# A fused attention and two-stage expert kernel: when the next expert's weights are split and loaded

## The chip, the cores and the metric

The kernel runs on one core of a Trainium2 chip. The metric is the device time of one execution in microseconds.

## The reference

Attention between 512 tokens and 32 state rows in each of 8 x 8 heads of width 64 gives 8 x 544 = 4352 rows of 512. A dense two-matrix layer of width 2048 follows, and then a layer of 8 experts of which each row takes one. That last layer is what the change is about:

```python
logits = x @ w_gate
e_idx = np.argmax(logits, axis=1)
...
for e in range(E):
    mask = e_idx == e
    if not mask.any():
        continue
    h = np.maximum(x[mask] @ w1[e], 0.0)
    ye = h @ w2[e]
    out[mask] = gate_w[mask, None] * eom[mask, e, None] * ye
```

w1 is 512 x 1024 and w2 is 1024 x 512 for each expert. Worked out from the reference's inputs, the experts take 512, 544, 1551, 567, 58, 544, 0 and 576 rows.

## The kernel before

The dense part fills the time until about 695 us. Its rows are scattered to a bucket for each expert in DRAM, each one padded to tiles of 128 rows. The rows above make 4, 5, 13, 5, 1, 5, 0 and 5 tiles, 38 in all, called T0 to T37 here. A table (lines 1447 to 1528) says for each tile at which row its bucket lies, whether the weights of the next expert are to be split in it (T_SPLIT), whether those of the one after it are to be loaded (T_LOAD), and which. Each engine runs `body(t)` for each tile, the first four written out and the others in a loop of four, and reads the table into registers with `entry`.

Each float32 matrix product is done as three fp32r products of high and low parts (line 37). So every operand is split: ScalarE copies the high part (`split_hi`, line 1071, four pieces of 128x1024 for each matrix), VectorE subtracts it for the low part (`split_lo`, line 478). Raw weights lie in `raw1` (w1) and `raw2` (w2), 2048 KB each, with one buffer for each. The split weights lie in `we`, in two slots, one for the expert at work and the other for the next one.

A tile goes through these steps. SyncE loads its rows (`load_rows`, line 567) and its gates, 2 KB (`load_gate`, line 578). VectorE turns them (`turn_rows`), ScalarE makes the high part (`rows_hi`, line 1096), VectorE the low part (`rows_lo`, line 1416). TensorE does 24 matmuls (`first`, line 900) into two banks, halves of 512 columns. ScalarE's relu empties them into `expert_hid` (line 1140). SyncE writes the two halves to `hidden` in DRAM (line 601) and fetches them back in turned strips (line 609). VectorE turns these (`turn_hidden`), ScalarE and VectorE split them (`hidden_hi`, `hidden_lo`), and TensorE does the 24 matmuls of `second` (line 917) two tiles later: its order is first(t), second(t-2), first(t+1), second(t-1). VectorE scales the result by the gate (`put_out`, three tiles later) and GpSimd scatters it.

ScalarE's body of a tile, in order: rows_hi(t+1), relu(t) in two halves, hidden_hi(t-1), then, if the tile before had T_SPLIT, the load of the next but one w1 (`load_w1`, line 1116, which waits until the w1 split is complete on VectorE), the split of w2, and the load of w2 (`load_w2`, which waits for VectorE too). If this tile has T_SPLIT, the split of w1 ends the body. T_SPLIT stands in the third tile of an expert (position 2), or in its last tile where it has fewer; T_LOAD is the same mark where an expert is left to load. ScalarE's queue is in order, so what a body does last holds up the rows of the next one.

SyncE's body: write both halves of the hidden tile, load the rows of t+3, load the gates of t, wait for the written halves (one semaphore, `hid_written`, counts both), fetch the hidden strips. relu's first half waits until both halves of the tile before are written.

Of the kernel before, what the change touches and what calls it, by code (L numbers as in the profile page):

```python
# [39 lines left out]
def emit_kernel(nc, x_rows, x_t_dram, keys, w_in, w_out, gates, w1, w2, out):  # L40
# [4 lines left out]
    E = w1.shape[0]  # L45
# [144 lines left out]
    def sc(name, shape, dtype=F32):  # L190
        n = 4
        for d in shape[1:]:
            n *= d
        scratch[0] += -(-n // 32) * 32
        assert scratch[0] <= late_at + 8192
        return at(name, scratch[0] - -(-n // 32) * 32, shape, dtype)

    T_ROW, T_LIVE, T_FINAL, T_ORD, T_SPLIT, T_LOAD, T_NEXT, T_SLOT, T_OTHER, T_FIRST, T_N = range(11)
# [20 lines left out]
    t_pos = sc("t_pos", [P, MT])  # L219
    t_ord = sc("t_ord", [P, MT])  # L220
    t_chg = sc("t_chg", [P, MT])
# [54 lines left out]
    def sem(name):  # L276
        if name not in sems:
            sems[name] = nc.alloc_semaphore(name)
        return sems[name]
# [58 lines left out]
    def is_b(b, n):  # L338
        return isinstance(b, int) and b == n
# [42 lines left out]
    def wait(eng, s, value):  # L382

        if isinstance(value, int) and value <= 0:
            return
        eng.wait_ge(sem(s), value)
# [33 lines left out]
    HALVES = F // BANK  # L420
# [21 lines left out]
    def entry(eng, t, column, max_val=1):  # L442

        return eng.value_load(table[0:1, column, bass.ds(t.n, 1)], min_val=0, max_val=max_val)  # L444
# [27 lines left out]
    def piece(n, i, part):  # L472
        return part * WPART + n * KD * F + i * PIECE
# [20 lines left out]
    def _(sp):  # L494
# [68 lines left out]
        def tile_rows(t):  # L563
            r = 0 if t.first else entry(sp, t, T_ROW, E * CAP)
            return buckets[bass.ds(r, P), :]

        def load_rows(t):
            place = t.slot % 2
            of_tile = tile_rows(t)

            if not (t.first or is_b(t.n, 1)):
                wait(sp, "xg_turned", t.n - 1)
            for j in range(STRIPS):
                sp.dma_start(xg[NS * j:NS * j + NS, place, :, :],  # L574
                             of_tile[:, P * j:P * j + P].rearrange("(s t) c -> t s c", t=NS)
                             ).then_inc(sem(f"xg_loaded{place}"), 16)

        def load_gate(t):
            of_tile = tile_rows(t)
            wait(sp, "out_ready", t.n - (RING - 1))  # L580
            sp.dma_start(gate_s[:, t.slot, :], of_tile[:, DM:ROW]).then_inc(sem(f"gate_loaded{t.slot}"), 16)
# [7 lines left out]
        e = sp.value_load(table[0:1, T_NEXT, MT:MT + 1], min_val=0, max_val=E - 1)  # L589
# [4 lines left out]
        def body(t):  # L594
            place = t.slot % 2

            if not (t.first or is_b(t.n, 1)):
                wait(sp, "hid_moved", 16 * STRIPS * (t.n - 1))
            for h in range(HALVES):
                wait(sp, "act_ready", HALVES * t.n + h + 1)  # L600
                sp.dma_start(hidden[place, :, h * BANK:h * BANK + BANK], expert_hid[:, h * BANK:h * BANK + BANK]
                             ).then_inc(sem("hid_written"), 16)
            if not (isinstance(t.n, int) and t.n + 3 >= MT):
                load_rows(t.plus(3))
            load_gate(t)
            wait(sp, "hid_written", 16 * HALVES * (t.n + 1))
            wait(sp, "hid_turned", HALVES * t.n)
            for j in range(STRIPS):
                sp.dma_start(hid_mv[NS * j:NS * j + NS, :, :, :],
                             hidden[place].rearrange("(s t) (h q c) -> q t h s c", t=NS, h=HALVES, c=P)[j]  # L610
                             ).then_inc(sem("hid_moved"), 16)

        def all_loaded(t):

            tiles = min(t.n + 4, MT)
            for s in range(2):
                sp.wait_ge(sem(f"xg_loaded{s}"), 16 * STRIPS * ((tiles - s + 1) // 2))
            sp.wait_ge(sem("hid_moved"), 16 * STRIPS * (t.n + 1))
            for s in range(RING):
                sp.wait_ge(sem(f"gate_loaded{s}"), 16 * ((t.n + 1 - s + RING - 1) // RING))  # L620
# [329 lines left out]
    def _(act):  # L950
# [120 lines left out]
        def split_hi(w, n, w_at, pieces=range(PIECES)):  # L1071

            wait(act, f"raw{w + 1}_loaded", 16 * (n + 1))
            raw = (raw1, raw2)[w]
            for i in pieces:
                act.activation(we[:, bass.ds(w_at + piece(w, i, HI), PIECE)], raw[:, i * PIECE:(i + 1) * PIECE],  # L1076
                               ACT.Copy).then_inc(sem(f"w{w + 1}_hi"), 1)
# [18 lines left out]
        def rows_hi(t):  # L1096
            slot = t.slot
            wait(act, "xg_turned", t.n + 1)

            wait(act, "hid2_ps", HALVES * (t.n - 1) if not t.first else 0)  # L1100
            act.activation(xg_t[HI][:, slot % 2, :, :], xg_raw[:, slot % 2, :, :], ACT.Copy
                           ).then_inc(sem("xg_t_hi"), 1)
# [6 lines left out]
        def hidden_hi(t):  # L1109
            slot = t.slot  # L1110
            for h in range(HALVES):
                wait(act, "hid_turned", HALVES * t.n + h + 1)
                act.activation(act_t[HI][:, slot % 2, h * 4:h * 4 + 4, :], act_raw[:, slot % 2, h * 4:h * 4 + 4, :],  # L1113
                               ACT.Copy).then_inc(sem("act_t_hi"), 1)

        def load_w1(e, n):

            wait(act, "w1_ready", n)
            act.dma_start(raw1[:], w1[bass.ds(e, 1)].rearrange("o p k f -> p (o k f)")
                          ).then_inc(sem("raw1_loaded"), 16)  # L1120

        def load_w2(e, n):

            wait(act, "w2_ready", n)
            act.dma_start(raw2[:], w2[bass.ds(e, 1)].rearrange("o p j d -> p (o j d)")
                          ).then_inc(sem("raw2_loaded"), 16)

        def body(t):

            if not t.last:  # L1130
                rows_hi(t.plus(1))
            split1 = entry(act, t, T_SPLIT)
            if not t.first:
                split2 = entry(act, t.plus(-1), T_SPLIT)
            for h in range(HALVES):
                wait(act, "hid2_ps", HALVES * t.n + h + 1)

                if h == 0:
                    wait(act, "hid_written", 16 * HALVES * t.n)
                act.activation(expert_hid[:, h * BANK:h * BANK + BANK], hid2_banks[t.slot % 2][:, h, :], ACT.Relu  # L1140
                               ).then_inc(sem("act_ready"), 1)
            if not t.first:
                hidden_hi(t.plus(-1))
                if is_b(t.n, 1):
                    load_w2(entry(act, Tile(0, MT), T_NEXT, E - 1), 1)


                before_it = t.plus(-1)
                with act.If(split2 > 0):
                    n = entry(act, before_it, T_ORD, E - 1) + 1  # L1150
                    other = entry(act, before_it, T_OTHER, WSLOT)
                    first_tile = entry(act, before_it, T_FIRST, MT)
                    load = entry(act, before_it, T_LOAD)
                    e = entry(act, before_it, T_NEXT, E - 1)
                    with act.If(load > 0):
                        load_w1(e, n + 1)

                    if not is_b(t.n, 1):
                        wait(act, "y2_ps", first_tile)
                    split_hi(1, n, other)  # L1160
                    with act.If(load > 0):
                        load_w2(e, n + 1)
            with act.If(split1 > 0):
                n = entry(act, t, T_ORD, E - 1) + 1
                other = entry(act, t, T_OTHER, WSLOT)
                wait(act, "hid2_ps", HALVES * t.n)
                split_hi(0, n, other)

        loops(act, body, hidden_hi)


    @blk.vector
    def _(dve):
# [261 lines left out]
        def chain(i):  # L1435

            steps[0] += 1
            i.then_inc(sem("table_step"), 1)
            dve.wait_ge(sem("table_step"), steps[0])
# [4 lines left out]
        def b3l(v, n, m):  # L1444
# [58 lines left out]
        chain(dve.tensor_copy(table[:, T_ORD, 0:MT], t_ord[:]))  # L1503

        chain(dve.tensor_tensor(t_chg[:, 0:MT - 1], t_ord[:, 1:MT], t_ord[:, 0:MT - 1], ALU.subtract))
        chain(dve.scalar_tensor_tensor(out=t_chg[:], in0=t_pos[:], scalar=2.0, in1=t_chg[:],
                                       op0=ALU.is_lt, op1=ALU.mult))
        chain(dve.scalar_tensor_tensor(out=t_chg[:], in0=t_pos[:], scalar=2.0, in1=t_chg[:],
                                       op0=ALU.is_equal, op1=ALU.add))

        chain(dve.scalar_tensor_tensor(out=t_start[:], in0=t_left[:], scalar=-1.0, in1=t_chg[:],
# [131 lines left out]
```

## Time and profile before

| | us |
|---|---|
| median of 3 runs | 1172.2 |
| lowest and highest | 1169.95, 1597.25 |
| the profiled execution | 1167.76 |
| its span, first to last instruction | 1166.0 |

The profile is of one execution. Its engines are PE (TensorE matmuls), PEld (weight loads), DVE (VectorE), ACT (ScalarE), POOL (GpSimd) and SP (SyncE); a q behind the name is the engine's own queue, where DMAs are issued. Matmuls are pipelined, so the mean duration of one in a row is longer than the distance of two starts. Idle time in brackets stands before an instruction, with what ended it.

### The profile page before, as it was taken

The page shows a single profiled execution, that of the slowest core. Times are in us where ns is not written, and L with a number is a line of the kernel's source. Part 1 is how long each engine was busy: PE and PEld are TensorE (multiplying, and loading weights), DVE is VectorE, ACT ScalarE, POOL GpSimd, SP SyncE. Part 2 cuts the span into 40 slices and gives each one's busy share as a digit, 9 for nine tenths or more (in the row PEclk, how much of TensorE's full clock was granted, in tenths as well). Part 3 has the DMA queues.
Part 4 walks back from the last instruction along what each step waited for, and adds up shares of the span by engine and source line. Part 5 has one row for each costly group of instructions (what it writes and reads, how often), then busy time and mean ns, then how long its engine had stood idle before and what let it go on. Part 6 is the DMA issues. An engine that isn't in the chain of part 4 may idle for free.

```text
span 1166.0 us, 20895 instructions
## 1 busy us (share of the span) xinstructions
PE 1127.7 (97%) x6358; PEld 886.0 (76%) x6359; DVE 639.4 (55%) x1247; ACT 466.8 (40%) x780; POOL 76.8 (7%) x96
## 2 busy tenths in 40 slices
PE   9999999999999999999999988989999999979995
PEld 7777777777777777777778977777888888858884
DVE  6675654655646556556564347557464435556632
ACT  4554434443444444434544351435342223344420
POOL 0000100101001001010010110010011010100000
PEclk9999999999999999999999989999999999989998
DMA  9210110101001100110020275677675444856442
GB/s 375 80 37 10 64 37 37 40 34 74 37 1 73 37 37 37 37 73 1 1 109 1 79 258 182 205 274 228 191 261 169 146 144 128 284 161 208 156 140 63
DMA packets 98783, 131.36 MB, mean 113 GB/s; under 512 B 13967, under 2 KB 75023, under 8 KB 94352
## 3 DMA queue, kind: packets, MB, share of 16 engines
q1 hardware_dynamic: 91360, 89.35, 23.7%
q10 hardware_dynamic: 1584, 23.07, 5.5%
q0 software_dynamic: 5760, 17.90, 4.0%
q8 instruction: 47, 0.77, 0.3%
q14 instruction: 32, 0.26, 0.1%
HBM read 85.86 MB, written 45.47 MB: 113 GB/s over the span
## 4 chain that ended last, share of the span: by engine, by line
PE 85%; DVE 4%; issue 3%; DMA 2%; SPq 2%; ACTq 2%; ACT 1%; DVEq 0%; POOL 0%; POOLq 0%
PE y_ps L855 33%; PE h_ps L837 15%; PE y_ps L928 13%; PE y_ps L912 7%; PE h_ps L912 6%; PE a_ps L812 2%; PE h_ps L827 2%; DMA hid_mv<-hidden 1%; ACTq L444 1%; DVE we L483 1%; PE a_ps L715 1%; PE a_ps L796 1%; PE a_ps L776 1%; DMA hidden<-expert_hid 1%; SPq L574 1%
## 5 line engine op out<-in xcount | busy, mean ns | idle before, releaser
L855 PE MATMUL y_ps<-w_out_hi,hid_hi 128*128 128x512 f32 x544 | 218.6, 402 | 0.0
L855 PE MATMUL y_ps<-w_out_lo,hid_hi 128*128 128x512 f32 x544 | 213.0, 392 | 0.0
L855 PE MATMUL y_ps<-w_out_hi,hid_lo 128*128 128x512 f32 x544 | 212.6, 391 | 0.0
L928 PE MATMUL y_ps<-we,act_t_hi 128*128 (+1 forms) x608 | 187.9, 390 | 4.4 <-issue 2.6
L1365 DVE SCALAR_TENSOR_TENSOR hid<-hid,h_ps 128x512 f32<-128x512 f32 (+1 forms) x144 | 94.4, 656 | 168.2 <-ACT hid L1035 168.2
L837 PE MATMUL h_ps<-att_hi,mix 128*128 128x512 f32 x512 | 184.5, 403 | 0.1
L1035 ACT ACTIVATE hid<-h_ps,three 128x512 f32<-128x512 f32 (+1 forms) x144 | 95.4, 662 | 177.4 <-PE h_ps L837 154.0
L855 PEld LDWEIGHTS y_ps<-w_out_hi,hid_hi 128*128 128x128 f32 x544 | 102.1, 188 | 51.1 <-issue 30.4
L928 PEld LDWEIGHTS y_ps<-we,act_t_hi 128*128 128x128 f32 x608 | 113.9, 188 | 30.3 <-issue 6.1
L1374 DVE TENSOR_TENSOR hid_lo<-hid,hid_hi 128x512 fp32r<-128x512 f32 (+1 forms) x144 | 94.8, 658 | 70.5 <-ACT hid_hi L1043 70.0
L1552 DVE STREAM_TRANSPOSE act_raw<-hid_mv 128x512 f32<-128x512 f32 x76 | 49.5, 690 | 132.7 <-DMA hid_mv<-hidden 131.3
L855 PEld LDWEIGHTS y_ps<-w_out_hi,hid_lo 128*128 128x128 f32 x544 | 102.2, 188 | 23.2
L928 PE MATMUL y_ps<-we,act_t_lo 128*128 (+1 forms) x304 | 118.6, 390 | 0.0
L855 PEld LDWEIGHTS y_ps<-w_out_lo,hid_hi 128*128 128x128 f32 x544 | 102.3, 188 | 20.0
L837 PEld LDWEIGHTS h_ps<-att_hi,mix 128*128 128x128 f32 x512 | 96.1, 188 | 27.8 <-issue 7.0
L1043 ACT ACTIVATE hid_hi<-hid 128x512 fp32r<-128x512 f32 (+1 forms) x144 | 87.4, 607 | 66.8 <-DVE hid L1365 66.8
L912 PE MATMUL h_ps<-we,xg_t_hi 128*128 (+1 forms) x304 | 97.1, 401 | 8.6 <-DVE we L483 7.6
L912 PE MATMUL y_ps<-we,xg_t_hi 128*128 x304 | 96.9, 400 | 8.4 <-DVE xg_t_lo L1419 8.4
L837 PE MATMUL h_ps<-att_lo,mix 128*128 128x512 f32 x256 | 99.9, 390 | 0.0
L483 DVE TENSOR_TENSOR we<-raw,we 128x1024 f32 (+1 forms) x55 | 63.9, 1220 | 30.4 <-ACT we L1076 30.3
L1113 ACT ACTIVATE act_t_hi<-act_raw 128x512 fp32r<-128x512 f32 x76 | 45.5, 630 | 76.5 <-DVE act_raw L1552 76.5
L912 PEld LDWEIGHTS h_ps<-we,xg_t_hi 128*128 128x128 f32 x304 | 57.8, 191 | 23.0 <-issue 9.8
(216 smaller groups left out, 1410.9 us busy)
## 6 DMA issues: line engine op xcount, KB each, us to landing
raw<-in_w ACTq DMA_DIRECT2D x11, 2048.0 KB, 8.4
hidden<-expert_hid SPq DMA_DIRECT2D x76, 256.0 KB
hid_mv<-hidden SPq DMA_DIRECT2D x152, 128.0 KB, 2.9
xg<-buckets SPq DMA_DIRECT2D x164, 64.0 KB, 1.9
xb<-in_x_rows SPq DMA_DIRECT2D x8, 1024.0 KB, 4.9
x_t<-in_x_t SPq DMA_DIRECT2D x7, 1024.0 KB, 5.0
buckets<-pad_row SPq DMA_DIRECT2D x8, 774.0 KB, 8.5
raw<-in_w SPq DMA_DIRECT2D x3, 2048.0 KB, 8.1
```

Source lines behind the costliest of these rows:

```text
L483: ins = eng.tensor_tensor(we[:, bass.ds(w_at + piece(w, i, LO), PIECE)], raw[:, i * PIECE:(i + 1) * PIECE], we[:, bass.ds(w_at + piece(w, ...
L812: i = pe.matmul(mix_bank(a, n, g)[NS * q:NS * q + NS, :], keys_of(a)[D * g:D * g + D, q, :], w_in_raw[D * g:D * g + D, q, mix_columns(n)], ...
L837: i = pe.matmul(h_ps[:, j % 2, 0:cols], mix[:, m % SLOTS, g, n % GO, wp, :], (att1_hi, att1_lo)[tp][:, g, 0:cols], start=(g == 0 and k == ...
L855: i = pe.matmul(y_ps[:, t, :], (hid_hi, hid_lo)[hp][:, hid_at(b, j), t * P:(t + 1) * P], w_out_s[wp][:, j, :], start=(j == 0 and m == 0), ...
L912: i = pe.matmul(hid2_banks[slot % 2][:, h, :], xg_t[xp][:, slot % 2, k, :], we[:, bass.ds(w_at + (wp * WPART + k * F + h * BANK), BANK)], ...
L928: i = pe.matmul(y2_ps[:, slot % 2, :], act_t[hp][:, slot % 2, f, :], we[:, bass.ds(w_at + (wp * WPART + KD * F + f * DM), DM)], start=(f = ...
L1035: act.activation(hid[:, hid_at(b, j), 0:cols], h_ps[:, j % 2, 0:cols], ACT.Relu, bias=three).then_inc(sem("relu_ready"), 1)
L1043: act.activation(hid_hi[:, hid_at(b, j), 0:cols], hid[:, hid_at(b, j), 0:cols], ACT.Copy).then_inc(sem("hid_hi_ready"), 1)
L1113: act.activation(act_t[HI][:, slot % 2, h * 4:h * 4 + 4, :], act_raw[:, slot % 2, h * 4:h * 4 + 4, :], ACT.Copy).then_inc(sem("act_t_hi"), 1)
L1365: dve.scalar_tensor_tensor(out=hid[:, hid_at(b, j), 0:cols], in0=hid[:, hid_at(b, j), 0:cols], scalar=6.0, in1=h_ps[:, j % 2, 0:cols], op0 ...
L1374: dve.tensor_tensor(hid_lo[:, hid_at(b, j), 0:cols], hid[:, hid_at(b, j), 0:cols], hid_hi[:, hid_at(b, j), 0:cols].bitcast(F32), ALU.subtr ...
L1552: dve.transpose(act_raw[:, slot % 2, h * 4:h * 4 + 4, :].rearrange("p f t -> p (f t)"), hid_mv[:, h, :, :].rearrange("p s (k f) -> p k s f ...
```

## The change

The split of the next expert's w1 stands in the second tile of an expert (position 1) and not in the third, and that of w2 one tile later, as before. The load of the next but one w1 stands behind the w1 split in the same body, and no longer ahead of the w2 split of the following tile. Each half of the hidden tile has its own semaphore, and each half of relu waits for its own. The gates are loaded behind the fetch of the hidden strips.

```diff
--- before.py
+++ after.py
@@ -599,16 +599,17 @@
             for h in range(HALVES):
                 wait(sp, "act_ready", HALVES * t.n + h + 1)
                 sp.dma_start(hidden[place, :, h * BANK:h * BANK + BANK], expert_hid[:, h * BANK:h * BANK + BANK]
-                             ).then_inc(sem("hid_written"), 16)
+                             ).then_inc(sem(f"hid_written{h}"), 16)
             if not (isinstance(t.n, int) and t.n + 3 >= MT):
                 load_rows(t.plus(3))
-            load_gate(t)
-            wait(sp, "hid_written", 16 * HALVES * (t.n + 1))
+            for h in range(HALVES):
+                wait(sp, f"hid_written{h}", 16 * (t.n + 1))
             wait(sp, "hid_turned", HALVES * t.n)
             for j in range(STRIPS):
                 sp.dma_start(hid_mv[NS * j:NS * j + NS, :, :, :],
                              hidden[place].rearrange("(s t) (h q c) -> q t h s c", t=NS, h=HALVES, c=P)[j]
                              ).then_inc(sem("hid_moved"), 16)
+            load_gate(t)
 
         def all_loaded(t):
 
@@ -1135,8 +1136,7 @@
             for h in range(HALVES):
                 wait(act, "hid2_ps", HALVES * t.n + h + 1)
 
-                if h == 0:
-                    wait(act, "hid_written", 16 * HALVES * t.n)
+                wait(act, f"hid_written{h}", 16 * t.n)
                 act.activation(expert_hid[:, h * BANK:h * BANK + BANK], hid2_banks[t.slot % 2][:, h, :], ACT.Relu
                                ).then_inc(sem("act_ready"), 1)
             if not t.first:
@@ -1152,8 +1152,6 @@
                     first_tile = entry(act, before_it, T_FIRST, MT)
                     load = entry(act, before_it, T_LOAD)
                     e = entry(act, before_it, T_NEXT, E - 1)
-                    with act.If(load > 0):
-                        load_w1(e, n + 1)
 
                     if not is_b(t.n, 1):
                         wait(act, "y2_ps", first_tile)
@@ -1163,8 +1161,12 @@
             with act.If(split1 > 0):
                 n = entry(act, t, T_ORD, E - 1) + 1
                 other = entry(act, t, T_OTHER, WSLOT)
+                load = entry(act, t, T_LOAD)
+                e = entry(act, t, T_NEXT, E - 1)
                 wait(act, "hid2_ps", HALVES * t.n)
                 split_hi(0, n, other)
+                with act.If(load > 0):
+                    load_w1(e, n + 1)
 
         loops(act, body, hidden_hi)
 
@@ -1503,9 +1505,9 @@
         chain(dve.tensor_copy(table[:, T_ORD, 0:MT], t_ord[:]))
 
         chain(dve.tensor_tensor(t_chg[:, 0:MT - 1], t_ord[:, 1:MT], t_ord[:, 0:MT - 1], ALU.subtract))
-        chain(dve.scalar_tensor_tensor(out=t_chg[:], in0=t_pos[:], scalar=2.0, in1=t_chg[:],
+        chain(dve.scalar_tensor_tensor(out=t_chg[:], in0=t_pos[:], scalar=1.0, in1=t_chg[:],
                                        op0=ALU.is_lt, op1=ALU.mult))
-        chain(dve.scalar_tensor_tensor(out=t_chg[:], in0=t_pos[:], scalar=2.0, in1=t_chg[:],
+        chain(dve.scalar_tensor_tensor(out=t_chg[:], in0=t_pos[:], scalar=1.0, in1=t_chg[:],
                                        op0=ALU.is_equal, op1=ALU.add))
 
         chain(dve.scalar_tensor_tensor(out=t_start[:], in0=t_left[:], scalar=-1.0, in1=t_chg[:],
```

## Rows read from the trace of the kernel before

**Rows 1.** The page, part 1: busy time of each engine.

```profile
PE 1127.7 (97%) x6358; PEld 886.0 (76%) x6359; DVE 639.4 (55%) x1247; ACT 466.8 (40%) x780; POOL 76.8 (7%) x96
```

**Rows 2.** Stretches: busy PE, PEld, DVE, ACT, POOL; granted clock; DMA share; GB/s.

```profile
760.00:780.00 20.00, 16.96 (x74) 13.43 (x73) 10.63 (x18) 6.72 (x12) 1.94 (x2) 1.00 0.86 293
...
880.00:900.00 20.00, 20.00 (x88) 16.37 (x88) 10.96 (x20) 7.21 (x12) 1.94 (x2) 1.00 0.55 167
...
1020.00:1040.00 20.00, 12.36 (x47) 9.73 (x46) 12.18 (x17) 7.87 (x11) 0.97 (x1) 0.83 0.29 92
```

**Rows 3.** The chain that ended last: start us, us, what (24 matmuls each).

```profile
717.80 7.41 PE y_ps L912 x24
...
817.18 5.48 PE y_ps L928 x24
...
822.65 5.59 PE h_ps L912 x24
...
1029.13 7.49 PE h_ps L912 x24
```

**Rows 4.** TensorE in order of time: start, us; in brackets idle before, releaser.

```profile
717.80 0.73 PE L912 MATMUL y_ps<-we,xg_t_hi 128*128 x2 [3.28 <-DVE xg_t_lo L1419]
...
743.84 0.74 PE L928 MATMUL y_ps<-we,act_t_hi 128*128 x2 [1.46 <-DVE act_t_lo L1559]
...
750.42 0.72 PE L912 MATMUL h_ps<-we,xg_t_hi 128*128 x2 [0.83 <-DVE xg_t_lo L1419]
...
764.74 0.73 PE L912 MATMUL y_ps<-we,xg_t_hi 128*128 x2 [3.04 <-DVE xg_t_lo L1419]
...
811.34 0.72 PE L912 MATMUL y_ps<-we,xg_t_hi 128*128 x2 [2.05 <-DVE xg_t_lo L1419]
...
1029.13 1.22 PE L912 MATMUL h_ps<-we,xg_t_hi 128*128 x2 [7.64 <-DVE we L483]
...
1149.63 0.73 PE L928 MATMUL y_ps<-we,act_t_hi 128*128 x2 [2.64 <-issue]
```

**Rows 5.** ScalarE and its DMA queue (ACTq) in order of time.

```profile
729.88 0.39 ACTq L1125 DMA_DIRECT2D raw<-in_w  x1
...
741.26 1.22 ACT L1113 ACTIVATE act_t_hi<-act_raw 128x512 fp32r<-128x512 f32 x2 [8.02 <-DVE act_raw L1552]
...
743.35 3.90 ACT L1076 ACTIVATE we<-raw 128x1024 f32 x4 [0.86 <-issue]
...
751.55 1.23 ACT L1113 ACTIVATE act_t_hi<-act_raw 128x512 fp32r<-128x512 f32 x2 [2.81 <-DVE act_raw L1552]
...
756.34 3.91 ACT L1076 ACTIVATE we<-raw 128x1024 f32 x4 [3.56 <-issue]
...
762.38 0.34 ACTq L1125 DMA_DIRECT2D raw<-in_w  x1
...
763.15 0.63 ACT L1101 ACTIVATE xg_t_hi<-xg_raw 128x512 fp32r<-128x512 f32 x1 [2.91 <-DVE we L483]
...
1004.54 0.34 ACTq L1125 DMA_DIRECT2D raw<-in_w  x1
...
1020.68 1.22 ACT L1113 ACTIVATE act_t_hi<-act_raw 128x512 fp32r<-128x512 f32 x2 [4.01 <-DVE act_raw L1552]
...
1022.92 3.90 ACT L1076 ACTIVATE we<-raw 128x1024 f32 x4 [1.02 <-issue]
```

**Rows 6.** VectorE in order of time.

```profile
763.81 0.69 DVE L1419 TENSOR_TENSOR xg_t_lo<-xg_raw,xg_t_hi 128x512 fp32r<-128x512 f32 x1 [1.60 <-ACT xg_t_hi L1101]
```

**Rows 7.** SyncE's DMA queue in order of time.

```profile
1007.18 0.83 SPq L601 DMA_DIRECT2D hidden<-expert_hid  x2
...
1015.11 2.56 SPq L609 DMA_DIRECT2D hid_mv<-hidden  x4
...
1137.95 1.91 SPq L574 DMA_DIRECT2D xg<-buckets  x4
...
1141.43 2.56 SPq L609 DMA_DIRECT2D hid_mv<-hidden  x4
```

## The prediction

> **What bounds the kernel now.** I read the page's busy times first, then the stretches, then the idle time ahead of TensorE's matmuls, and last the queues of ScalarE and SyncE around each idle stretch. TensorE is busy for 1127.7 of 1166.0 us [rows 1]. In the expert stage it is at 20.00 of 20 us in an ordinary stretch, at the full clock of 2.4 GHz, and at 12.36 of 20 with a mean grant of 0.83 in the one that holds the worst gap [rows 2]. So only gaps count. A tile costs TensorE 5.59 us in `first` and 5.48 us in `second` [rows 3], 11.05 together with the rounding of the trace.
>
> The gaps [rows 4]: 3.28 us ahead of T1, 1.46 ahead of second(T1), 0.83 ahead of T4, 3.04 ahead of T5, 2.05 ahead of T9, 7.64 ahead of T28, 2.64 ahead of the last `second`. The first one stands behind the planner's table, which keeps its length. After the one of 7.64 the 24 matmuls took 7.49 us against 5.6, 1.9 us more [rows 3], while the clock's grant fell. What the change can touch is 1.46 + 0.83 + 3.04 + 2.05 + 7.64 + 1.9 + 2.64 = 19.6 us, 1.7% of the time. The reader should see from this that a gain of over 2% is out of reach, and that a loss of that size needs new gaps.
>
> Two of these gaps end when VectorE has made the next rows' low parts, which stand behind ScalarE's split of the second weights. ScalarE splits from 756.34, issues the w2 load at 762.38, since it waits for VectorE's half of the split, and only then turns to the next tile's rows at 763.15 [rows 5]. VectorE follows at 763.81 [rows 6] and TensorE at 764.74. The gap of 7.64 is expert 4's single tile T27: the split of expert 5's w1 starts on ScalarE at 1022.92, and TensorE starts 6.2 us after it, at 1029.13. The split was late because hidden_hi of T26 started at 1020.68 [rows 5], since the hidden tile was fetched from 1015.11 only, 7.9 us after its write was issued at 1007.18, beside the w2 load of 1004.54 [rows 5, 7].
>
> **The change, step by step.** The tiles are 38: T0-3, 4-8, 9-21, 22-26, 27, 28-32, 33-37. Before, the w1 splits fall in T2, T6, T11, T24, T27, T30. After, in T1, T5, T10, T23, T27, T29. The work in pieces is the same. Three things are new in the order on ScalarE.
>
> (a) *The split moves, and the w1 load moves into its body.* After hidden_hi the body took 0.9 to 1.0 us to the split (743.35 after 741.26 + 1.22; 1022.92 after 1020.68 + 1.22) [rows 5]. Two more table entries at some 0.5 us each make it 2.0. From the split's start to the w1's readiness are 6.2 us, and a load behind it lets the next rows start 6.8 us after the split's start (763.15 less 756.34) [rows 5]. Before, the rows followed the w1 split at once, after 3.9 us. So a body with a w1 split gets 1.0 + 2.9 = 3.9 us longer, and the following one, which loses the issue and its branch, 0.6 shorter (split 3.0 after hidden_hi instead of 3.6).
>
> T1: the w2 load is issued at 729.88 [rows 5], right behind hidden_hi(T0). With 0.4 for it and 2.0 for the entries the split starts at 732.3 and ends with w1 ready at 738.5; rows_hi(T3) starts at 739.3, rows_lo(T3) ends at 740.7, and TensorE, done with second(T0) at 736.6, starts T3 at 740.9: a new gap of 4.3 us. This is the dearest item: rows_hi(T3) is queued behind the split, and relu(T2) behind rows_hi.
> T2: relu 740.8 to 741.9, hidden_hi(T1) to 743.1, w2 split at 746.1, w2 load at 752.1, rows_hi(T4) at 752.9, TensorE starts T4 at 754.5 against 750.42 [rows 4]: 4.1 late. second(T1) needs no wait, so 1.46 is saved in this.
> T3 to T5: no split in T3 and T4. The write of T3 (755.0) meets the w2 load of 752.1; from write to fetch I take the 7.9 us of [rows 7], so the fetch goes at 762.9 and nobody waits for it. TensorE goes on without a gap: T5 starts at 754.5 + 11.1 = 765.6 against 764.74. The 3.04 is gone: 0.9 late.
> T5 and T6: hidden_hi(T4) ends at 777.2, the split of w1 starts at 779.2, rows_hi(T7) at 786.1, just in time for T7 at 787.8. hidden_hi(T5) to 790.4, w2 split at 793.4, rows_hi(T8) at 800.2, T8 at 801.8 instead of 798.9: a gap of 2.9. T9 then starts at 812.9 against 811.34: its own 2.05 is gone. Sum at T9: 1.5 us late.
> T10, T11: by the same steps T13 is 0.3 late. T23 and T24, on the old clock of times: TensorE ends first(T23) at 811.34 + 14 x 11.05 + 5.6 = 971.6, hidden_hi(T22) is done 1.9 later, the w1 split starts at 975.5, rows_hi(T25) at 982.3 for a need of 988.1. hidden_hi(T23) ends at 986.3, the w2 split starts at 989.3, rows_hi(T26) at 996.1 for a need of 999.2, less the 1.5 that rows_hi and rows_lo take. Nothing is lost.
> T26 to T28: the loads of expert 5 are issued at about 981.5 and 995.3 instead of some time before, and at, 1004.54. The write of T25 (998.2) meets the second one and is fetched at 1006.1. The write of T26 follows on SyncE at 1009.3, meets no load, and is fetched 3.5 to 4.2 us later, at about 1013.0 instead of 1015.11. Hidden_hi(T26) comes 5.6 us after its fetch as before, at 1018.6 instead of 1020.68, the split with its two more entries 3.2 later at 1021.8, TensorE at 1028.0 instead of 1029.13: 1.1 saved. A gap of 6.5 stays. For the clock behind it I have 7.64 (slow) and 3.04 (not slow) [rows 3, 4]; 6.5 lies nearer the first, so I count nothing back.
> T29, T30: four bodies with splits in a row, T27 to T30. T31's rows are in time by 1.9, T32 is 0.2 late.
>
> (b) *Gates last.* SyncE ended the issue of the rows at 1139.86 and began the fetch of the last hidden tile at 1141.43; between stand the gate's issue and its registers [rows 7]. Without them the fetch goes 1.2 us earlier, if the hidden tile is written by then. The last `second` sits in a gap of 2.64 [rows 4] and gets them: -1.1. The gate's DMA of 2 KB is needed three bodies later only, and queues nothing but the next write, which comes later anyway. In the middle the 1.2 us are cover, and I used them in the steps above where a fetch was late.
>
> (c) *Each half's own write.* relu's second half never starts before the second write, the first may start up to 1 us earlier behind a slow write. The bounds are 0 and -1 at each slow write; TensorE is at 20.00 of 20 there, so 0.
>
> Bounds for (a): if the queue on ScalarE catches up at once behind T3, T9 starts 6 x 11.05 after 740.9, at 807.2, 4.1 early; if every step slips, 4 late. For T28: 4.0 saved by a split that only waits for relu(T27), and 1.9 of clock with it; or none.
>
> The new gap of 4.3 us ahead of T3 may bring the slow clock too. I charge nothing for it: 1.8 us more in T3 (7.41 less 5.59) end second(T1) at 753.8, and T4 waits for its rows until 754.5 either way.
>
> Sum: +1.5 (T9) + 0.3 (T13) - 1.1 (T28) + 0.2 (T32) - 1.1 (end) = -0.2 us on the profiled execution's 1167.76 us, so 1167.6. The runs shown have a median of 1172.2, 4.4 above that execution; with this I forecast 1172.
>
> **The rivals.**
> *Faster, no gap but the start's.* The early bodies catch up behind T3 (-4.1 at T9) and T28 is gained by 4.0 and 1.9, the end by 1.1: 4.1 + 4.0 + 1.9 + 1.1 = 11 less, 1161 us. For it: the ordinary stretch is full and shows cover [rows 2]. Against: T27's split still waits for hidden_hi of T26.
> *Slower, ScalarE is the bound at each change of expert.* The w1 body and the w2 body are 3.3 us longer together (3.9 less 0.6). Where the reserve is under that, the next rows come late. With no reserve at the changes in T5, T10, T23 and T29, 4 x 3.3 = 13 us are added to the 4.3 at T3, less the 3.04 and 2.05: +12, 1184 us. It decides from the point at which rows_hi two tiles after a w1 split starts later than TensorE's end of its running `second`. For it: the old pattern already had 3.04 and 2.05 there [rows 4]; against it: T12 and T24 had none. The clock can make it worse. After 3.28 us without a matmul ahead of T1 the 24 took 7.41 us instead of 5.59, and after the 3.04 ahead of T5 the stretch stayed at its full clock [rows 2 to 4], so the rows leave open what a gap near 3 does. As a mechanism of this kernel: a loss of 1.9 at each of five gaps, 9.5 more, 1193 us. The Trainium skill, TensorE: Matmul & The Clock Gate, "HAM oscillation — how this bites in real kernels", has the idle gaps of a loop bring the slow clock back each time. By that rule this rival comes to 1193, by the row of T5 to 1184; the trace bears it out at two of three gaps.
> *It does not do what it says.* The last fetch waits for its write and not for the gate, and T28 for relu: then the early loss alone is left, +2, 1174 us.
>
> **How the numbers follow.** The forecast 0.50, faster rival 0.22, slower 0.18 (0.06 of it with the clock), no effect 0.10. The forecast's own range is 1165 to 1178. From 1161 to 1182 the range leaves out most of the slower rival and the tail of the faster, some 2 in 10. A difference of 2% is 23 us, which is also about what a measurement of this kernel can tell from no change: faster than 1149 needs more than all gaps, 0.02; slower than 1195, 0.05; within, 0.93.
>
> **What would show it.** Right: a gap of about 4 us ahead of T3, near 741; T5 within 1 us of 765.6; T28 near 1028 plus the shift; a last gap of about 1.5; w1 loads 6.2 us behind a w1 split on ScalarE's queue. Wrong: no gap ahead of T3, or a gap of over 1 us ahead of T13, T26 or T32 (the slower rival), or none ahead of T28 (the faster one).

## The result and the profile after

| | before | after |
|---|---|---|
| median, us | 1171.08 (4 runs) | 1195.74 (4 runs) |
| ratio | 1 | 1.0222, interval 1.0193 to 1.0252 |
| span of the profiled execution | 1166.0 | 1193.1 |

The changed kernel is slower by 2.2%, where 1172 had been forecast with a range up to 1182. The ratio leaves out the one slow run of before, 1597.25 us; the medians don't. (The median of before is 1171.08 beside this run, and between 1171.0 and 1172.4 beside the experiments.)

The page of the changed kernel, parts 1 and 3: busy times, and queue 14, which carries ScalarE's instructions (packets, MB, share). That it is ScalarE's is seen from e9 below, in which only code of ScalarE differs.

```profile
PE 1136.7 (95%) x6358; PEld 892.0 (75%) x6359; DVE 642.7 (54%) x1247; ACT 467.4 (39%) x780; POOL 76.8 (6%) x96
...
q14 instruction: 68, 0.56, 0.1%
```

The same queue on the page of the kernel before:

```profile
q14 instruction: 32, 0.26, 0.1%
```

TensorE is busy 9.0 us longer than in [rows 1] for the same 6358 matmuls, and idle for 56.4 us instead of 38.3. These are 9.0 and 18.1 us, 27.1 together, the whole difference of the spans. The first goes with the slow clock behind the gaps (the mean grant fell from 0.988 to 0.978), the second is the gaps. Queue 14 is the clue: 36 more fetches of instructions, 68 instead of 32.

TensorE of the changed kernel in order of time, with the idle time in brackets, to be laid beside [rows 4]:

```profile
743.57 1.22 PE L913 MATMUL y_ps<-we,xg_t_hi 128*128 x2 [6.30 <-issue]
...
757.64 0.72 PE L913 MATMUL h_ps<-we,xg_t_hi 128*128 x2 [1.11 <-DVE xg_t_lo L1421]
...
808.08 1.21 PE L913 MATMUL h_ps<-we,xg_t_hi 128*128 x2 [4.83 <-DVE xg_t_lo L1421]
...
873.42 1.22 PE L913 MATMUL y_ps<-we,xg_t_hi 128*128 x2 [8.02 <-DVE xg_t_lo L1421]
...
1009.22 0.72 PE L913 MATMUL y_ps<-we,xg_t_hi 128*128 x2 [1.37 <-DVE xg_t_lo L1421]
...
1023.58 1.14 PE L913 MATMUL h_ps<-we,xg_t_hi 128*128 x2 [3.09 <-DVE xg_t_lo L1421]
...
1055.53 1.22 PE L913 MATMUL h_ps<-we,xg_t_hi 128*128 x2 [8.04 <-DVE we L483]
...
1103.78 0.73 PE L913 MATMUL h_ps<-we,xg_t_hi 128*128 x2 [1.20 <-DVE xg_t_lo L1421]
...
1176.70 0.73 PE L929 MATMUL y_ps<-we,act_t_hi 128*128 x2 [0.93 <-issue]
```

These are T3, T4, T8, T13, T25, T26, T28, T32 and the last `second`. The gap ahead of T13, 8.02 us, stands in the loop where the kernel before had none. TensorE starts T9 9.7 us later than before (821.05 against 811.34), T13 17.8 (873.42 against 855.63), T26 24.3, and the last `second` 27.1. The chain that ended last shows the price of the clock at two of them, against 5.59 in [rows 3]:

```profile
864.76 6.89 issue
...
873.42 7.43 PE y_ps L913 x24
...
1055.53 8.42 PE h_ps L913 x24
```

What made the gap of 8.02 is ScalarE, in order of time:

```profile
863.84 0.35 ACTq L1126 DMA_DIRECT2D raw<-in_w  x1
871.83 0.63 ACT L1102 ACTIVATE xg_t_hi<-xg_raw 128x512 fp32r<-128x512 f32 x1 [10.13 <-issue]
...
906.92 0.64 ACT L1102 ACTIVATE xg_t_hi<-xg_raw 128x512 fp32r<-128x512 f32 x1 [2.28 <-issue]
...
1000.86 0.36 ACTq L1120 DMA_DIRECT2D raw<-in_w  x1
1007.63 0.63 ACT L1102 ACTIVATE xg_t_hi<-xg_raw 128x512 fp32r<-128x512 f32 x1 [8.90 <-issue]
```

The w2 load goes out at 863.84, and ScalarE does nothing until 871.83; the chain has 6.89 us of this as "issue", time in which it waited for nothing that the profile shows, between the branch of line 458 and the next instruction. That is the turn of the loop over four tiles (T11 to T12). At 906.92 (T15 to T16) the turn, with no load under way, leaves ScalarE idle for 2.28. At T23 to T24 the w1 load of 1000.86 stands just ahead of a turn, and it costs over 6 us again. In the kernel before the same view at a turn with a w2 load just ahead of it (T7 to T8) is

```profile
808.70 0.34 ACTq L1125 DMA_DIRECT2D raw<-in_w  x1
809.75 0.63 ACT L1101 ACTIVATE xg_t_hi<-xg_raw 128x512 fp32r<-128x512 f32 x1 [3.19 <-issue]
```

where rows_hi follows the load by 1.05 us; the 3.19 hold the wait for VectorE too. The chain of before has for this turn

```profile
809.34 0.23 issue
```

and the same 0.2 us from the branch to the next instruction at each of its seven turns. Between 830 and 1110 us queue 14 shows 28 fetches in the changed kernel:

```profile
q14 instruction: 28, 0.23, 0.3%
```

and before it has no line at all in this stretch. So it looks as if the loop's code stayed with ScalarE before, and is fetched anew in each turn now. This is what the experiments test. The trace has the time of each fetch as well. Queues 10 (ScalarE's loads) and 14 in the 4 us behind the branch of 864.71, and then up to 872.0:

```profile
q10 hardware_dynamic: 89, 1.46, 103.2%
...
q14 instruction: 2, 0.02, 1.2%
```

The first stretch has no fetch at all; the two start at 868.86 and 870.02, when 91 and 120 of the load's 144 packets have gone out, and ScalarE goes on at 871.65. At T15 to T16, with no load under way, two fetches start within 1.1 us of the branch of 903.66:

```profile
q14 instruction: 2, 0.02, 6.3%
```

and ScalarE goes on at 906.72. A plain count of ScalarE's instructions, from the listing of each program, puts the loop at 742 to 1046 before (304) and at 763 to 1091 after (328): each of the four bodies has two table entries more, and is 6 instructions longer in all.

### The profile page after: what moved, and what is told of

Read it like the earlier page. It is cut to its first block, busy times and chain, and to the rows that moved or that the text cites. A ratio compares the mean times of both kernels' runs of the same rounds, so it can differ in the third digit from the quotient of the medians.

```text
span 1193.1 us, 20974 instructions
## 1 busy us (share of the span) xinstructions
PE 1136.7 (95%) x6358; PEld 892.0 (75%) x6359; DVE 642.7 (54%) x1247; ACT 467.4 (39%) x780; POOL 76.8 (6%) x96
## 4 chain that ended last, share of the span: by engine, by line
PE 77%; issue 5%; DVE 5%; ACTq 4%; DMA 3%; ACT 3%; SPq 2%; DVEq 1%; POOL 0%; POOLq 0%
PE y_ps L856 32%; PE h_ps L838 15%; PE y_ps L929 10%; PE h_ps L913 6%; PE y_ps L913 5%; ACTq L444 3%; PE a_ps L813 2%; DVE we L483 2%; PE h_ps L828 2%; DMA hid_mv<-hidden 1%; ACT we L1077 1%; DMA hidden<-expert_hid 1%; PE a_ps L716 1%; SPq L609 1%; PE a_ps L797 1%
## 5 line engine op out<-in xcount | busy, mean ns | idle before, releaser
L913 PE MATMUL h_ps<-we,xg_t_hi 128*128 (+1 forms) x304 | 100.6, 413 | 18.9 <-DVE xg_t_lo L1421 10.8
L913 PE MATMUL y_ps<-we,xg_t_hi 128*128 x304 | 99.7, 410 | 19.7 <-DVE xg_t_lo L1421 13.4
L913 PEld LDWEIGHTS y_ps<-we,xg_t_hi 128*128 128x128 f32 x304 | 59.2, 196 | 35.6 <-issue 22.0
```

What stands on the lines that cost most here:

```text
L913: i = pe.matmul(hid2_banks[slot % 2][:, h, :], xg_t[xp][:, slot % 2, k, :], we[:, bass.ds(w_at + (wp * WPART + k * F + h * BANK), BANK)], ...
```

## The experiments

**e1, a shorter loop.** All of the change, with T_LOAD as the value 2 of T_SPLIT.

```diff
-                    load = entry(act, before_it, T_LOAD)
...
-                    with act.If(load > 0):
+                    with act.If(split2 > 1):
...
-                load = entry(act, t, T_LOAD)
...
-                with act.If(load > 0):
+                with act.If(split1 > 1):
```

> The changed kernel with T_LOAD folded into T_SPLIT (value 2 for split and load), so ScalarE reads two table entries fewer in each tile; its loop of four tiles has 296 instructions instead of 328 (before: 304). All three parts of the change are kept. Theory A (instruction fetch: since the loop has grown, ScalarE fetches code again in each turn, 36 more fetches on queue 14 than before, and the fetches stand behind the 2048 KB weight loads): the fetches between 830 and 1110 us fall to 0 as in the kernel before, the idle times of 6 to 10 us ahead of rows_hi at the turn of the loop vanish, 1172 to 1180 us. Theory B (the queue alone: the split and the load ahead of the next rows make the gaps): only the four entries' time is saved, 1190 to 1194 us.

1171.78 us, ratio to before 1.0008 (0.9983 to 1.0033), no line of queue 14 between 830 and 1110 us. The loss of 2.2% is gone although the moved split, the load behind it and one of the two added entries are still there. The two entries that it saves are run twelve times in all, which is 6 us at the prediction's 0.5 us each, and not 24. Its gaps:

```profile
741.18 1.21 PE L913 MATMUL y_ps<-we,xg_t_hi 128*128 x2 [3.92 <-issue]
...
803.19 0.73 PE L913 MATMUL h_ps<-we,xg_t_hi 128*128 x2 [4.06 <-DVE xg_t_lo L1419]
...
1033.30 1.22 PE L913 MATMUL h_ps<-we,xg_t_hi 128*128 x2 [7.36 <-DVE we L483]
...
1152.41 0.72 PE L929 MATMUL y_ps<-we,act_t_hi 128*128 x2 [1.45 <-issue]
```

They are the prediction's four, forecast at 4.3, 2.9, 6.5 and 1.5, and from T2 on there is no other over 1 us.

**e2 and e3, the kernel before with longer code.** Instructions in a branch that is never taken, inside ScalarE's loop (e2) or ahead of it. The diff is e2's; in e3 the condition is `is_b(t.n, 3)`, and there are five entries.

```diff
+            if not isinstance(t.u, int):
+                with act.If(split1 > 1):
+                    for _ in range(1):
+                        entry(act, t, T_ORD, E - 1)
             with act.If(split1 > 0):
```

> The kernel before with 24 instructions more in ScalarE's loop of four tiles (328, as many as the changed kernel has), in a branch that is never taken; nothing else is changed. Theory A (size of the loop): instruction fetches on queue 14 all through the loop as in the changed kernel, idle time of some us on ScalarE at turns of the loop, and 1176 to 1190 us. Theory B: no more than the 8 to 9 compares at 0.1 us each, 1171 to 1173 us, and no fetch between 830 and 1110 us.

> The kernel before with 17 instructions more on ScalarE ahead of the loop, never run, so the loop starts where the changed kernel's starts (within 4 instructions) but keeps its 304. If the place of the loop in the code decides and not its size, fetches all through the loop and the time of e2. If the size decides, or under theory B, no fetches in the loop and 1171 to 1173 us.

1173.3 us, 1.0013 (0.9989 to 1.0037), and 1173.34, 1.0008 (0.9982 to 1.0034), with no fetch in the loop in either. So neither the loop's size (328, as after) nor its start (759) was enough, and the first form of the theory was wrong. They end at 1070 and 1063; what was left was the place of the loop's end.

**e5 and e9, both pieces.** The loop at 762 to 1090 (e5, meant to meet the changed kernel's 763 to 1091; 742 and 20 are 762, where its expectation says 763) and at 777 to 1105 (e9).

> The kernel before with both never-run pieces on ScalarE: 20 instructions ahead of the loop and 24 in it, so that the loop lies at 763 to 1090 in a plain count, within one instruction of the changed kernel's 763 to 1091. Each piece alone (ends at 1070 and 1063) brought no fetch. Theory A2 (code comes in blocks, and the loop of the changed kernel reaches into one block too many, at a border between 1070 and 1091): fetches on queue 14 all through the loop, about 28 between 830 and 1110 us as in the changed kernel, idle time of 2 us on ScalarE at a turn without a load under way and 6 to 7 us with one; 1178 to 1192 us. Theory C (the fetches come from what the changed kernel does and not from where its loop lies): no fetch in the loop, 1172 us.

> As e5 (the kernel before with never-run instructions ahead of ScalarE's loop and in it), with 15 more ahead: the loop lies at 777 to 1105 and reaches past the changed kernel's end, 1091. e5, which ends at 1090, had no fetch. Theory A2 (a border of the code's blocks just behind 1090, and a loop over one block too many is fetched in each turn): about 28 fetches on queue 14 between 830 and 1110 us, and more than before by 5 to 20 us (1177 to 1192), most where a weight load is issued just ahead of a turn (T7 to T8, T27 to T28). Theory C (the changed kernel's own branches bring the fetches): none, 1173 us.

e5 took 1173.63 us, 1.0025 (0.9999 to 1.0051), without a fetch: a miss. e9, 15 instructions further on, took 1182.94, 1.0097 (1.0073 to 1.0120), with

```profile
q14 instruction: 30, 0.25, 0.3%
```

between 830 and 1110 us. All it does differently from e5 lies in code that never runs. ScalarE of e9 at the turn T7 to T8, where a w2 load has just been issued, and at T15 to T16, where none has:

```profile
810.56 0.34 ACTq L1125 DMA_DIRECT2D raw<-in_w  x1
818.35 0.63 ACT L1101 ACTIVATE xg_t_hi<-xg_raw 128x512 fp32r<-128x512 f32 x1 [9.93 <-issue]
...
901.56 0.63 ACT L1101 ACTIVATE xg_t_hi<-xg_raw 128x512 fp32r<-128x512 f32 x1 [3.43 <-issue]
```

7.79 us from load to rows_hi instead of 1.05 is the symptom of the changed kernel, in the kernel before. TensorE's gap ahead of T9 grew from 2.05 to 8.12. The fetches are as many as in the changed kernel, and the loss over e5 is 0.7% only. One of e9's turns meets a load's packets, four of the seven of the changed kernel do (T7, T11, T23 and T27).

**e6, the changed kernel, complete, with its loop moved.** 77 never-run instructions ahead of it, so that it lies at 840 to 1168.

> The changed kernel, complete, with 77 instructions more on ScalarE ahead of the loop, never run, which move the loop to 840 to 1168. Theory A2: with blocks of 128 (8.2 KB for each fetch, 64 bytes for each instruction) and a border between 1070 and 1091, others lie between 814 and 835 and between 1198 and 1219, so the loop touches one block fewer: no fetch in the loop, and the time falls to 1171 to 1176 us although the program is longer. Theory C: fetches and 1195 us as in the changed kernel, or more.

1177.92 us, 1.0060 (1.0035 to 1.0086), no fetch in the loop; 1171 to 1176 had been expected. So the changed kernel's own branches are not what brings the fetches. The longer of the two forms of the changed kernel is the faster one. 1.0222 less 1.0060 is 1.6%, 19 us: the price of the fetched loop, in this kernel, with some 0.4% on either side for the two intervals. What is left, 0.6%, is dearer than e1 by 0.5%. Part of this may be code too: ahead of the loop, in T1, the split stood behind a slow issue of the w2 load and 5.59 us of "issue" in e6 as in the changed kernel (5.62), against 2.80 in e1,

```profile
729.59 2.67 ACTq L1126 DMA_DIRECT2D raw<-in_w  x1
734.84 3.90 ACT L1077 ACTIVATE we<-raw 128x1024 f32 x4 [5.59 <-issue]
```

and its gap ahead of T3 is 6.15 against 3.92. A fetch on queue 14 starts in the middle of this slow issue, at 731.30 in the changed kernel and at 730.68 in e6. In e1 the issue took 0.39 us, and the next fetch came at 735.33. That the fetch is what held it up fits, but no run tests it.

**e13, how large the blocks are.** The kernel before, its loop of 304 moved to 945 to 1249.

> The kernel before with 203 never-run instructions ahead of ScalarE's loop and none in it: the loop of 304 lies at 945 to 1249. So far, loops that end at 1046, 1063, 1070, 1090 and 840 to 1168 are not fetched again, those of 763 to 1091 and 777 to 1105 are. Theory D (blocks of 256 instructions, 16 KB, of which two stay; borders at 835, 1091, 1347): this loop lies in two blocks, no fetch on queue 14 between 830 and 1110 us, 1171 to 1174 us. Theory E (blocks of 128, the size of one fetch of 8.2 KB, of which three stay; borders at 835, 963, 1091, 1219): it touches four blocks, so about 28 fetches and 1178 to 1185 us, as e9. Theory F (longer code costs by itself): fetches or a loss here, since this program is the longest.

1179.76 us, 1.0064 (1.0041 to 1.0087), and 30 fetches between 830 and 1110 us. Seven places of the loop are now known: 742-1046, 759-1063, 742-1070, 762-1090 and 840-1168 stay, 777-1105 and 945-1249 are fetched, as is the changed kernel's. Blocks of 128 instructions with a border at about 1091 and others 128 apart fit all of them: a loop that touches three blocks stays, one that touches four is fetched, 28 to 30 times in 280 us, which at 44 us for a turn are four to five a turn. The other runs (e1, e4, e7, e8, e10, e11 and e12) show no fetch between 830 and 1110 us either. That longer code costs by itself (theory F) is answered by e6, which is 77 instructions longer than the changed kernel and 1.6% faster.

The Trainium skill, Runtime: NRT & Kernel Launch, "Instruction fetch mechanics", gives 32 KiB of instruction memory for an engine such as this, 512 instructions in blocks of 256, and says that a taken branch whose target isn't in the current two blocks makes the engine wait for a fetch. The trace agrees with the waiting: 6.89 us behind the branch of T11, where the kernel before has 0.23. It doesn't agree with the block: by 256 with a border at 1091 the loop of e13 would lie in two blocks and stay, and by the counts above no other border does better. One fetch moves 0.56 MB / 68 = 8.2 KB; with the 64 bytes for an instruction that the page's 32 KiB for 512 come to, an estimate, this is 128 instructions.

**e4, e7, e12, e11, the parts alone.** The tile shift alone (two constants of the table), the gates' load last alone, a semaphore for each half alone, and the shorter marks alone, each in the kernel before.

> The kernel before with the tile shift alone (both weight splits one tile earlier; load order, waits and gates as before); the code has the same length. Theory A: no fetches in the loop; T28 gains 1 to 2 us, and the new gap ahead of T3 costs about 1.5 us by T9: 1169 to 1176 us. Theory B (position of the splits is what costs, with the queue): over 1180 us.

> The kernel before with the gates' load behind the fetch of the hidden strips, and nothing else. By the prediction's step (b) the last idle time of 2.64 us ahead of second(T37) falls by 1.1 and the hidden fetches behind it come 1.2 us earlier: 1170 to 1172 us. If the written half is what the fetch waits for: no difference, 1172.4.

> The kernel before with a semaphore for each written half and relu's halves each waiting for their own, and nothing else. By the prediction's step (c): nothing, 1171 to 1173 us; the first relu behind a slow write may start up to 1 us earlier (5 times), which shows in ScalarE's idle time and not in TensorE's.

> The kernel before with one mark for split and load, so that two table entries a tile are saved in the bodies with a w2 split (one executed, 0.5 us each, six times); shift, load order, gates and waits as before. It says how much of e8's 0.63% is the shorter code: 1169 to 1172 us if little, 1166 if the early gaps (3.04 and 2.05) each shrink by 0.5 and T28 with them.

| kernel | median, us | ratio to before | interval |
|---|---|---|---|
| e4, shift | 1169.63 | 0.9979 | 0.9956 to 1.0002 |
| e7, gates last | 1166.99 | 0.9965 | 0.9940 to 0.9990 |
| e12, halves | 1171.22 | 1.0008 | 0.9994 to 1.0022 |
| e11, shorter marks | 1169.31 | 0.9980 | 0.9961 to 1.0000 |

None of these four costs time. The gates gain 0.35% (1166.99 us, where 1170 to 1172 had been expected). The last fetch of hidden strips moved up behind the rows, and the last gap went from the 2.64 of [rows 4] to 1.07. In e7 this is

```profile
1137.51 1.96 SPq L574 DMA_DIRECT2D xg<-buckets  x4
1139.58 2.87 SPq L608 DMA_DIRECT2D hid_mv<-hidden  x4
```

on SyncE's queue, and on TensorE

```profile
1147.73 0.72 PE L928 MATMUL y_ps<-we,act_t_hi 128*128 x2 [1.07 <-issue]
```

The shift brought T28's gap from 7.64 to 5.09 and opened 2.02 ahead of T3 and 3.53 ahead of T4.

**e8 and e10, with and without the load order.** e8 is e1 with the next but one w1 loaded in the w2 body, as before. e10 is e1 without the shift. e8 against e1:

```diff
+                    with act.If(split2 > 1):
+                        load_w1(e, n + 1)
...
-                e = entry(act, t, T_NEXT, E - 1)
...
-                with act.If(split1 > 1):
-                    load_w1(e, n + 1)
```

> The changed kernel without its load order (the next but one w1 is loaded in the w2 body, as before), and with one mark for split and load: the tile shift, the gates last and each half's own write remain; the loop has 287 instructions. If the load behind the w1 split holds up the next rows by 2.9 us, as in the prediction's step (a), this one loses the gaps of 3.9 and 4.1 us ahead of T3 and T8 that e1 has, in part: 1163 to 1168 us. If those gaps come from the shift alone: 1169 to 1172 us.

> The changed kernel with one mark for split and load (as e1, loop of 296) and with the tile shift undone: w1 is split in the third tile, and the w1 load follows its split in the same body; gates last and each half's own write stay. If the load behind the split costs by itself (rows two tiles on held up by 2.9 us at each change of expert): 5 us or more above e8, 1170 to 1175 us. If only load order and shift together cost, since both meet at T1 to T3: 1164 to 1168 us.

e8 took 1164.54 us, 0.9937 (0.9912 to 0.9963), e10 1175.49, 1.0040 (1.0017 to 1.0063). From e8 to e1 only the load order is added, with the table entry that it needs, and it costs 1.0008 less 0.9937, 0.7% or 8 us, with some 0.35% on either side. TensorE's gap ahead of T3 is 1.11 in e8, and 3.92 in e1:

```profile
738.44 0.72 PE L913 MATMUL y_ps<-we,xg_t_hi 128*128 x2 [1.11 <-DVE we L483]
...
1027.68 1.22 PE L913 MATMUL h_ps<-we,xg_t_hi 128*128 x2 [5.54 <-DVE we L483]
...
1148.03 0.72 PE L929 MATMUL y_ps<-we,act_t_hi 128*128 x2 [1.46 <-issue]
```

Without the load behind it, rows_hi(T3) follows the split at once (735.57, the split from 731.76), instead of 6.5 us after its start. On the other hand e8 has a gap of 3.25 ahead of T4, where e1 has none of 1 us. e10 is 1.0% above e8. The two differ by the shift too, which is worth 0.2% alone (e4), so most of the 1.0% is the load order, and it costs by itself; e10's gap ahead of T28 is 9.48. A run with neither the shift nor the load order, but with all the rest, wasn't made. e8 beats both kernels; of its 0.63%, e11 alone has 0.20, e7 0.35, e4 0.21, each with an interval of some 0.2 on either side.

## Why the prediction was wrong

**What bounds it.** Right: only gaps and the clock behind them count, and the 27.1 us are 18.1 of idle and 9.0 of busy time. "A loss of that size needs new gaps" is what came.

**(a), the step that failed.** "Two more table entries at some 0.5 us each make it 2.0" priced the entries as time in a body. They are also 24 instructions in ScalarE's loop, and with the 21 ahead of it they moved its end over a border. So "T10, T11: by the same steps T13 is 0.3 late" and "T23 and T24 ... Nothing is lost" were wrong: the turns T11 to T12 and T23 to T24 cost ScalarE 6.9 and over 6 us, TensorE 8.02 ahead of T13, 1.37 ahead of T25 and 3.09 ahead of T26. The "0.4 for" the w2 load's issue in T1 was 2.69, which put the split at 735.51 for a forecast of 732.3, the gap ahead of T3 at 6.30 for 4.3. Code was in no term of the sum and in no rival, though the page of before showed queue 14, and the stretch of the loop showed nothing on it. "The work in pieces is the same" had been checked for engines' work alone.

**(a), what held, and what was mis-sized.** With the fetch taken away (e1) the early steps came as worked out: T3, T4 and T5 start at 741.18, 754.70 and 765.83, for 740.9, 754.5 and 765.6. From T8 on two terms were too small. The gap ahead of T8 is 4.06 and not 2.9, and it brought the slow clock, which is in no term: the 24 matmuls took 7.41 us instead of 5.59. So T9 starts at 815.89 and not at 812.9. The gain of 1.1 ahead of T28 was 0.28: the gap is 7.36, for a forecast of 6.5. In the profiled executions the last `second` of e1 starts 2.8 us later than before (1152.41 against 1149.63), where the sum had -0.2. The medians can't tell the two: 1.0008, from 0.9983 to 1.0033. The load order's cost is shown apart by e8 and e1, 8 us; the prediction had it as 2.9 us in each w1 body and most of it lost in cover.

**(b).** Right in sign and about in size at the end: -1.1 forecast, and the gap went from 2.64 to 1.07 (e7). All of e7 gained 0.35%, 4 us with some 3 on either side. Where the rest would lie, if it is real, is not shown.

**(c).** Right: nothing (e12).

**The clock.** "I count nothing back" at T28 held: after 8.04 idle us the 24 matmuls took 8.42. "I charge nothing for it" at T3 held too. The clock was slow there, but T4 still waited 1.11 us for its rows in the changed kernel, and started at 754.70 for 754.5 in e1. What had no term was the slow clock in T8, T13 and T26: in the changed kernel the 24 took 7.65 us in T8 and 7.43 in T13. For a gap near 3 us the runs still leave open what it does. The gap ahead of T5 was 3.04 us in the kernel before and 3.17 in e3, and the granted clock stayed at 1.00; it was 2.48 in e11 and the clock fell to a mean of 0.73 over the next 5.8 us. The length of the gap alone doesn't tell.

**The rivals.** The slower one named the size (1193 with the clock) and places at which the gaps came, but its mechanism, a queue without reserve, is not what made them: e1 and e6 have the same queue. Its sign, a gap of over 1 us ahead of T13, T26 or T32, came at all three (8.02, 3.09, 1.20), and would have confirmed it wrongly: in e1, with the same order of split and load, there is none, and in e6 one of 1.14 ahead of T13. That load and split ahead of the rows cost 0.7% is its true part. The chance of 0.05 for over 2% slower, and an upper end of 1182, had followed from gaps of queue work alone.

## What to carry to other kernels

A loop on an engine has a size and a place in that engine's code. Count its instructions before adding any, and look at the instruction queues in the stretch of the loop: none there means that it stays, and some in each turn that it doesn't. Then shorten the loop, or move it with code that never runs (as e6 did, 1.6% from 77 instructions). Where it must fetch, keep large loads from being issued just ahead of a turn.

A load that waits for another engine belongs behind the work that others are waiting for. Here it stood ahead of the next rows and cost 0.7%; e8, which leaves it where it was, keeps what the other parts gain.

## What was not expected of the hardware

Each loop passes seven turns. From the branch to ScalarE's next instruction behind it the kernel before takes 0.2 us at every one. The fetched loops of the changed kernel, e9 and e13 take, in 21 turns:

| | turns | from branch to next instruction, us | first fetch starts, us behind the branch |
|---|---|---|---|
| no weight load under way | 15 | 2.5 to 3.8 | 0.1 to 1.2 |
| packets of a load of 2048 KB under way | 6 | 5.8 to 7.0 | 3.7 to 4.6 |

Each of the 21 turns has one or two fetches in it. The fetch packets themselves take 0.31 us each at T11; what grows is the time until the first one starts. So the trace shows the fetch held back while a load's packets go out. Where the two meet on their way is not shown.

Table entries read while a load was under way took up to 1.32 us instead of 0.28, in the chain of the changed kernel:

```profile
852.75 1.32 ACTq L444
...
854.40 1.11 ACTq L444
...
855.84 0.28 ACTq L444
```

These lie in T11's body, behind the w1 load of 848.27. It is not so each time: from 690 us on 12 of the 33 reads that met a load took 0.6 us or more, and none of the 108 others over 0.7; in the kernel before it is 10 of 19. So this is older than the change, and no cause of the 2.2%. And the place of the border is known to one instruction only by a plain count of the listing: e5 ends at 1090 and stays, the changed kernel ends at 1091 and doesn't. That both counts are exact to one is not shown.
